# The last 64 features of two token slots flipped in one TensorE operation, with rows, weights and the opening laid out for it

### What does this kernel compute?

```python
# x (2, 4096, 192), weight_gen (2, 4096, 8 heads, 7 taps); all fp32
w = softmax(weight_gen, axis=-1)
out = np.einsum('bshk,bskhg->bshg', w, x_unf)      # 7-tap causal convolution, 24 features a head
x = out.reshape(8192, 192)

h = x @ w_in                                       # 192 -> 2048
P = a[0] + a[1]*h + a[2]*h**2 + a[3]*h**3
Q = 1.0 + np.abs(b[0])*np.abs(h) + np.abs(b[1])*h**2
x = (P / (Q + 1e-06)) @ w_out                      # 2048 -> 192

xn = x / np.sqrt(np.mean(x*x, axis=-1, keepdims=True) + 1e-06) * rms_g
g, val = xn @ w_gate, xn @ w_val                   # 192 -> 1536, twice
return (silu(g) * val) @ w2_out                    # 1536 -> 192
```

### What was edited?

The rows to be flipped are laid out flat: the 128 a features of the four slots first, then the 64 b features of the four slots. For this the features are chosen by heads: the first 16 of each head's 24 are the a part, the last 8 the b part, and the rows of `w_in` are loaded in that order. A flip of two slots' b features takes one transpose of 128 columns; ScalarE and VectorE then work the b part in two pieces of 64x256, which cross between partition halves. The doubled columns are gone. The warm-up has 13 matmuls, on a tile that VectorE zeroes. The opening lists of all engines are new; block 1 has five tap tiles in place of four.

```diff
-WARM = 20
+WARM = 13
...
-        conv = sb("conv", [P, SLOTS, D + DB])
+        conv, flat = sb("conv", [P, SLOTS, D]), sb("flat", [P, ROW])
...
+        G, GA = D // H, DA // H
+        def firsts(tile, d=DA):
+            return tile[:, 0:SLOTS * DA].rearrange("p (a d) -> p a d", d=d)
+        def lasts(tile, d=DB):
+            return tile[:, SLOTS * DA:ROW].rearrange("p (a d) -> p a d", d=d)
...
+        w_heads = w_in.rearrange("(h g) f -> h g f", g=G)
-            ([w_in[0:DA, 0:EARLY]], up1_a[:, 0:EARLY], up1_ah[:, 0:EARLY], up1_al[:, 0:EARLY]),
-            ([w_in[DA:D, 0:EARLY]] * 2, up1_b[:, 0:EARLY], up1_bh[:, 0:EARLY], up1_bl[:, 0:EARLY]),
+            ([w_heads[:, 0:GA, 0:EARLY]], up1_a[:, 0:EARLY], up1_ah[:, 0:EARLY], up1_al[:, 0:EARLY]),
+            ([w_heads[:, GA:G, 0:EARLY]] * 2, up1_b[:, 0:EARLY], up1_bh[:, 0:EARLY], up1_bl[:, 0:EARLY]),
...
+        def pairs(tile):
+            return tile.rearrange("p (b s t) -> p b s t", b=2, s=2)
+        def stacked(bank_):
+            return bank_[:, 0:2 * P].rearrange("p (b t) -> p b t", b=2)
...
 # GpSimd, the last tap added
-                    pool.tensor_tensor(conv_twice, conv[:, :, DA:D], product[:, :, DA:D], ALU.add)
-                    pool.tensor_tensor(conv_rows, conv_rows, product, ALU.add).then_inc(conv_ready, 1)
+                    wait(pool, xt_ready, blk * 2)
+                    pool.tensor_tensor(firsts(flat, GA)..., done[:, :, :, 0:GA], rows[:, :, :, 0:GA], ALU.add)
+                    pool.tensor_tensor(lasts(flat, G - GA)..., done[:, :, :, GA:G], rows[:, :, :, GA:G], ALU.add)
...
 # ScalarE, high part (xn_high alike)
-                act.activation((x_ah, x_b)[part][:, :], x_bank(blk, part), ACT.Copy)
+                    last = stacked(x_bank(blk, 1))
+                    act.activation(pairs(x_b)[0:DB, :, 0, :], last[0:DB], ACT.Copy)
+                    act.activation(pairs(x_b)[0:DB, :, 1, :], last[DB:P], ACT.Copy)
...
 # VectorE: block 0's products, in two instructions each; low part (xn_low alike)
-                dve.tensor_tensor(by_slot(FIRST[n]), slot_heads(rows_of(k)), slot_heads(taps_of(k, 0)), ALU.mult)
+                dve.tensor_tensor(firsts(FIRST[n], GA), rows[:, :, 0:GA], taps[:, :, 0:GA], ALU.mult)
+                dve.tensor_tensor(lasts(FIRST[n], G - GA), rows[:, :, GA:G], taps[:, :, GA:G], ALU.mult)
-                    dve.tensor_tensor(x_b[DB:P, :], x_bank(blk, 1)[DB:P, :], x_b[DB:P, :], ALU.subtract)
+                    dve.tensor_tensor(pairs(x_b)[DB:P, :, 1, :], last[DB:P], pairs(x_b)[0:DB, :, 1, :], ALU.subtract)
+                    dve.tensor_tensor(pairs(x_b)[DB:P, :, 0, :], last[0:DB], pairs(x_b)[0:DB, :, 0, :], ALU.subtract)
...
 # TensorE, transposes of blocks 2 on, and of the normalised rows
-                for j in range(SLOTS):
-                    done = pe.transpose(out_bank[:, j * P:(j + 1) * P], rows[:, j, part * DA:(part + 1) * DA], ident[:, :])
+                if part == 0:
+                    for j in range(SLOTS):
+                        done = pe.transpose(out_bank[:, j * P:(j + 1) * P], rows[:, j * DA:(j + 1) * DA], ident[:, :])
+                else:
+                    for n in range(SLOTS // 2):
+                        done = pe.transpose(out_bank[:, n * P:(n + 1) * P], rows[:, SLOTS * DA + n * P:SLOTS * DA + (n + 1) * P], ident[:, :])
 # TensorE, flip and add of blocks 0 and 1
-                for j in range(SLOTS):
-                    for half in range(0, P, DB):
-                        done = pe.matmul(x_bank(blk, 1)[half:half + DB, j * P:(j + 1) * P], rows[:, j, DA:D], ident[:, :], ...)
+                for n in range(SLOTS // 2):
+                    done = pe.matmul(x_bank(blk, 1)[:, n * P:(n + 1) * P], rows[:, SLOTS * DA + n * P:SLOTS * DA + (n + 1) * P], ident[:, :], ...)
...
-            pe.wait_ge(consts, 3)
+            pe.wait_ge(warm, 1)
             for n in range(WARM):
-                pe.matmul(bank[XPOSE_BANK[0]][:, 0:P], ident[:, :], ident[:, :], start=True, stop=True)
+                pe.matmul(bank[XPOSE_BANK[0]][:, 0:P], seed[:, 0:P], seed[:, 0:P], start=True, stop=True)
+            pe.wait_ge(consts, 3)
```

More of the change, by code:

```diff
@@ L82 @@
 PE_OPENING = opening("""
[L83 to L92, removed]
@@ L103 @@
-up1 14 2 < xnx 0 1, down1 3 2, up1 15 2 < xnx 1 1, down1 4 2, xpose 0 3 < up1 12 2, down2 11 0, down1 5 2,
-xpose 1 3 < up1 13 2, gate 0 1 < up1 14 2, down1 6 2, gate 1 1 < up1 15 2, down1 7 2, gate 2 1 < xpose 1 3,
-value 0 1 < xpose 0 3, gate 3 1 < gate 0 1,
+up1 0 0, up1 1 0, up1 2 0, up1 3 0, up1 4 0 < up1 0 0, up1 5 0 < up1 1 0, up1 6 0 < up1 4 0, tap 0 1,
+up1 7 0 < up1 5 0, up1 8 0 < up1 2 0, tap 1 1, up1 9 0 < up1 6 0, tap 2 1, tap 3 1, up1 10 0 < up1 7 0,
+up1 11 0 < up1 3 0, tap 4 1, down1 0 0, tap 5 1, tap 6 1, up1 12 0 < up1 9 0, up1 13 0 < up1 11 0,
@@ new lines @@
+up1 14 0 < up1 10 0, up1 15 0 < up1 8 0, down1 1 0, down1 2 0, down1 3 0, down1 4 0, down1 5 0, down1 6 0,
+down1 7 0, down1 8 0, down1 9 0, up1 0 1 < up1 12 0, up1 1 1 < up1 14 0, up1 2 1 < up1 15 0, up1 3 1 < up1 13 0,
+down1 10 0, up1 4 1 < up1 0 1, up1 5 1 < up1 1 1, down1 11 0, down1 12 0, down1 13 0, down1 14 0,
+up1 6 1 < up1 4 1, down1 15 0, up1 7 1 < up1 5 1, up1 8 1 < up1 2 1, up1 9 1 < up1 6 1, xnx 0 0 < up1 7 1,
+down1 0 1, down1 1 1, xnx 1 0 < up1 8 1, down1 2 1, up1 10 1 < xnx 0 0, up1 11 1 < up1 3 1, up1 12 1 < up1 9 1,
@@ new lines @@
+down1 3 1, down1 4 1, down1 5 1, up1 13 1 < up1 11 1, up1 14 1 < up1 10 1, up1 15 1 < xnx 1 0,
+xpose 0 2 < up1 12 1, down1 6 1, down1 7 1, xpose 1 2 < up1 13 1, gate 0 0 < up1 14 1, value 0 0 < xpose 0 2,
+gate 1 0 < up1 15 1, gate 2 0 < xpose 1 2, gate 3 0 < gate 0 0, value 1 0 < gate 1 0, up1 0 2 < value 0 0,
+up1 1 2 < gate 3 0, down2 0 0, down1 8 1, down2 1 0, down1 9 1, gate 4 0 < gate 2 0, up1 2 2 < value 1 0,
+value 2 0 < up1 0 2, value 3 0 < up1 1 2, up1 3 2 < gate 4 0, down1 10 1, down2 2 0, up1 4 2 < value 2 0,
@@ new lines @@
+gate 5 0 < up1 2 2, up1 5 2 < value 3 0, down1 11 1, down2 3 0, down1 12 1, up1 6 2 < up1 4 2,
+value 4 0 < up1 3 2, down1 13 1, value 5 0 < gate 5 0, up1 7 2 < up1 5 2, gate 6 0 < value 4 0, down2 4 0,
+down1 14 1, down2 5 0, down1 15 1, value 6 0 < value 5 0, gate 7 0 < up1 6 2, gate 8 0 < up1 7 2,
+up1 8 2 < value 6 0, value 7 0 < gate 6 0, up1 9 2 < gate 7 0, down2 6 0, gate 9 0 < value 7 0,
+gate 10 0 < up1 8 2, up1 10 2 < gate 8 0, value 8 0 < up1 9 2, value 9 0 < gate 9 0, value 10 0 < gate 10 0,
@@ L106 @@
+down2 7 0, down1 0 2, down2 8 0, gate 11 0 < up1 10 2, up1 11 2 < value 9 0, down1 1 2, value 11 0 < value 8 0,
+down1 2 2, up1 12 2 < value 11 0, xnx 0 1 < gate 11 0, down1 3 2, down2 9 0, down1 4 2, xnx 1 1 < value 10 0,
+up1 13 2 < up1 11 2, down1 5 2, down2 10 0, up1 14 2 < xnx 0 1, xpose 0 3 < up1 12 2, up1 15 2 < xnx 1 1,
+down2 11 0, xpose 1 3 < up1 13 2, down1 6 2, gate 0 1 < up1 14 2, down1 7 2, gate 1 1 < up1 15 2,
+value 0 1 < xpose 0 3, gate 2 1 < xpose 1 3, gate 3 1 < gate 0 1,
 """)
@@ L119 @@
[L119 to L123, removed]
+linear 0 0, linear 1 0, piece 4 0, linear 2 0, linear 3 0, table 0 0, linear 4 0, abs 0 0, linear 5 0, root 0 0,
@@ new lines @@
+abs 1 0, square 0 0, root 1 0, square 1 0, linear 6 0, abs 2 0, root 2 0, piece 5 0, linear 7 0, linear 8 0,
+linear 9 0, square 2 0, piece 6 0, abs 3 0, root 3 0, linear 10 0, linear 11 0, abs 4 0, root 4 0, square 3 0,
+square 4 0, exp 0 2, abs 5 0, linear 12 0, piece 7 0, piece 8 0, linear 13 0, root 5 0, square 5 0, linear 14 0,
+abs 6 0, x_high 0 1, x_high 1 1, root 6 0, linear 15 0, square 6 0, linear 0 1, linear 1 1, abs 7 0, linear 2 1,
+root 7 0, linear 3 1, square 7 0, piece 9 0, abs 0 1, abs 1 1, root 0 1, square 0 1, linear 4 1, linear 5 1,
@@ new lines @@
+root 1 1, square 1 1, linear 6 1, abs 2 1, root 2 1, ss 0 0, linear 7 1, linear 8 1, square 2 1, linear 9 1,
+abs 3 1, root 3 1, square 3 1, xn_high 0 0, xn_high 1 0, linear 10 1, linear 11 1, abs 4 1, linear 12 1,
+root 4 1, abs 5 1, linear 13 1, linear 14 1, linear 15 1, x_high 0 2, root 5 1, square 4 1, x_high 1 2,
+silu 0 0, square 5 1, silu 1 0, abs 6 1, abs 7 1, silu 2 0, silu 3 0, linear 0 2, root 6 1, linear 1 2,
+root 7 1, square 6 1, exp 0 3, silu 4 0, linear 2 2, linear 3 2, linear 4 2, linear 5 2, square 7 1, abs 0 2,
@@ L124 @@
+silu 5 0, abs 1 2, root 0 2, square 0 2, root 1 2, square 1 2, linear 6 2, linear 7 2, silu 6 0, ss 0 1,
+abs 2 2, abs 3 2, silu 7 0, linear 8 2, linear 9 2, silu 8 0, silu 9 0, silu 10 0, linear 10 2, root 2 2,
+square 2 2, root 3 2, silu 11 0, linear 11 2, square 3 2, abs 4 2, linear 12 2, root 4 2, xn_high 0 1,
+xn_high 1 1, abs 5 2, root 5 2, linear 13 2, linear 14 2, linear 15 2, y 0 0, x_high 0 3,
 """)
 DVE_OPENING = opening("""
-horner 0 0, horner 1 0, horner 2 0, horner 3 0, horner 4 0, horner 5 0, qy 0 0, py 0 0, horner 6 0, horner 7 0,
@@ L138 @@
-xn 0 1, horner 8 2, horner 9 2, horner 10 2, glu 8 0, glu 9 0, glu 10 0, glu 11 0, qy 2 2, qy 3 2, horner 11 2,
-py 2 2, newton 2 2,
```

(153 more changed lines are left out.)

31 lines of the change are left out of this document (removed).

### Where does the old version spend its time?

One profiled execution on the slowest core, in us unless ns is written; L12 is line 12 of the kernel. 1 busy time (PEld: TensorE's weight loads), 2 busy tenths in 40 slices (PEclk: granted clock), 3 DMA queues, 4 the chain that ended last, 5 costly groups with the idle time before them and its releaser, 6 DMA issues.

```text
span 1404.9 us, 21113 instructions
## 1 busy us (share of the span) xinstructions
PE 1380.4 (98%) x7352; PEld 1241.0 (88%) x7352; DVE 1164.4 (83%) x1523; ACT 1078.3 (77%) x1456; POOL 398.1 (28%) x287
## 2 busy tenths in 40 slices
PE   9968999999999999999999999999999999999999
PEld 7757889898989989999899998989998999998988
DVE  7999989889888888889788888888888888888622
ACT  5987978887787987878887787888778797787521
POOL 4353342413233240423314133240423324000000
PEclk9988999999999999999999999999999999999999
DMA  9200000000100000000000100000000000000000
GB/s 253 70 0 32 1 32 13 32 13 1 43 0 31 11 31 11 0 31 11 31 11 0 42 0 31 11 31 11 0 31 11 31 12 1 12 1 1 12 12 12
DMA packets 13261, 32.43 MB, mean 23 GB/s; under 512 B 1703, under 2 KB 7717, under 8 KB 13217
## 3 DMA queue, kind: packets, MB, share of 16 engines
q1 hardware_dynamic: 12480, 31.65, 7.1%
q10 hardware_dynamic: 736, 0.20, 0.1%
HBM read 25.55 MB, written 6.29 MB: 23 GB/s over the span
## 4 chain that ended last, share of the span: by engine, by line
PE 91%; DVE 5%; ACT 3%; issue 1%; POOL 0%; ACTq 0%; POOLq 0%; DVEq 0%
PE dn L898 39%; PE bank L887 10%; PE bank L888 10%; PE bank L889 10%; PE bank L892 10%; PE bank L893 10%; PE bank L907 2%; DVE den L814 1%; DVE num L819 1%; DVE num L806 1%; DVE num L825 1%; DVE num L803 1%; ACT num L656 1%; PE bank L993 1%; ACT den L654 0%
## 5 line engine op out<-in xcount | busy, mean ns | idle before, releaser
L898 PE MATMUL dn<-dn_w,num 128*128 128x192 f32 x2048 | 375.6, 328 | 8.4 <-DVE num L825 8.4
L898 PEld LDWEIGHTS dn<-dn_w,num 128*128 128x128 f32 x2048 | 341.1, 191 | 15.5 <-DVE num L825 10.0
L654 ACT ACTIVATE den<-bank,coef 128x512 f32<-128x512 f32 x256 | 175.9, 687 | 163.5 <-PE bank L893 153.8
L898 PE MATMUL dn<-dn_w,glu 128*128 128x192 f32 x1536 | 279.6, 326 | 0.0
L898 PEld LDWEIGHTS dn<-dn_w,glu 128*128 128x128 f32 x1536 | 255.0, 190 | 4.1
L803 DVE TENSOR_TENSOR num<-num,bank 128x512 f32<-128x512 f32 x256 | 174.8, 683 | 91.5 <-ACT num L656 90.2
L819 DVE SCALAR_TENSOR_TENSOR num<-num,coef,seed 128x1024 f32<-128x1024 f32 x128 | 164.9, 1288 | 49.0 <-ACT seed L677 48.5
L656 ACT ACTIVATE num<-bank,coef 128x512 f32<-128x512 f32 x256 | 200.0, 781 | 0.0
L850 DVE TENSOR_TENSOR glu<-glu,bank 128x512 f32<-128x512 f32 x192 | 131.1, 683 | 79.5 <-PE bank L893 77.1
L601 POOL TENSOR_TENSOR conv<-conv,prod 128x768 f32<-128x768 f32 x70 | 128.3, 1833 | 230.9 <-DVE den L814 111.9
L804 DVE SCALAR_TENSOR_TENSOR den<-den,coef,bank 128x512 f32<-128x512 f32 x256 | 189.9, 742 | 0.0
(11 more groups left out here) (126 smaller groups left out, 2029.8 us busy)
## 6 DMA issues: line engine op xcount, KB each, us to landing
x_in<-in_x_dram SPq DMA_DIRECT2D x14, 960.0 KB
out_dram<-y_out SPq DMA_DIRECT2D x15, 384.0 KB, 2.3
w_blk<-in_weight_gen_dram SPq DMA_DIRECT2D x14, 112.0 KB, 2.0
dn_w<-in_moe_w_out_dram SPq DMA_DIRECT2D x1, 1536.0 KB, 12.7
dn_w<-in_moe_w_out_dram SPq DMA_DIRECT2D x1, 1152.0 KB, 18.2
num<-in_moe_w_in_dram SPq DMA_DIRECT2D x2, 384.0 KB, 6.1
num<-in_moe_w_in_dram SPq DMA_DIRECT2D x4, 192.0 KB, 6.0
x_in<-in_x_dram SPq DMA_DIRECT2D x1, 768.0 KB
```

The source lines that it names most:

```text
L654: act.activation(chunk(den, c % 8), h, ACT.Abs, scale=B_RAW[:, 1:2])
L898: done = pe.matmul(banks[:, j // 2, j % 2 * D:(j % 2 + 1) * D], acts[:, j * P:(j + 1) * P], w, start=first and j % 2 == 0, stop=last, skip ...
```

### How long did it take before?

| what | value |
|---|---|
| median of 3 runs | 1404.58 us (1403.9 to 1405.78) |
| the profiled execution: its own time, its span | 1406.7 us, 1404.9 us |
| TensorE busy | 1380.4 us (98%) |
| VectorE busy | 1164.4 us (83%) |
| ScalarE busy | 1078.3 us (77%) |
| GpSimd busy | 398.1 us (28%) |
| chain that ended last | TensorE 91%, VectorE 5%, ScalarE 3% |

### What was expected?

TensorE was taken to bound the kernel from about 160 us, VectorE and ScalarE before. The sum was 1404.6 - 7.8 (transposes) - 3 (opening) = 1393.8 us; predicted 1393.5 us, range 1387 to 1399.

### Faster or slower?

The edit hardly moved the run time (-0.26%).

| kernel | median us (lowest to highest), runs | ratio to before, 95% interval |
|---|---|---|
| before | 1405.18 (1403.9 to 1406.44), 11 | 1 |
| changed | 1401.58 (1399.68 to 1403.83), 11 | 0.9974 (0.9966 to 0.9983) |

The account below looks back on a forecast made before the run.

Parts of the forecast that it names:

- the full stretch: From about 160 us, where TensorE never rests; 56 transposes fewer at 0.14 us each were to save 7.8 us.
- A shorter warm-up and shorter flips: At the very start: flips of six matmuls, about 1.6 us, make the a part ready at 15.3 us, 3.3 us sooner.
- the 18.6 us: In the kernel before, the time at which five flips of about 2.1 us, following the warm-up without a gap, end.
- The opening keeps about 3 us of this: Before 160 us: of the 3.3 us by which the a part comes sooner, about 3 us stay as gain.
- the split products: At the start on VectorE: seven split products delay it, and the flips that follow, by about half a microsecond.
- The new lists: The new order lists were to give or take a few microseconds around the sum of 1393.8 us.
- The rival: Opening: TensorE, already idling 7 us in 20, drops to the lower clock for longer; 1409 us, chance of slower 0.02.
- The loss of 15 us: Opening: what the lower TensorE clock with badly placed VectorE list entries would cost, giving 1409 us.

### Why was the prediction wrong?

The main cause of the measured outcome: **the load of the first layer's weights by heads keeps the DMA engines only half as busy, and that costs 6 to 7 us in the opening.** Its source pattern has the 8 heads as its slowest dimension, the outermost one of the pattern. In the changed kernel the share of the DMA engines at 8 to 12 us is 0.48, before it was 0.91. With the rows loaded in their own order and all else as changed, the kernel took 1395.11 us and not 1401.58. With rows interleaved and 16 as the slowest dimension it took 1394.82 us, and interleaved with 8 it took 1402.14 us. (In these three kernels, and in the next one, features and rows of weights do not belong together; only their times count.) The load by heads alone, put into the kernel before, made it 3.8 us slower (ratio 1.0027, 1.0016 to 1.0038). The Trainium skill, in "DMA: Bandwidth & Descriptors", section "Why a DMA increments its semaphore by 16 and not by 1", says that a transfer is spread over the largest number of DMA engines up to 16 that divides the slowest dimension on both sides; for 8 heads against 128 partitions that is 8. The traces agree: at 8 to 12 us the shares are 0.39 to 0.49 in the five kernels with 8, and 0.81 to 0.91 in the three with 16 or more. And for the same 31.65 MB the five have 12408 packets on the load queue and the three 12480, which is 8 packets fewer for each of the nine transfers of these weights.

How the late load costs time: the third piece of the weights arrives at 15.5 us, and ScalarE, working in order, holds the flipped `x` behind it by 0.8 us. The transfer of block 1's `x`, issued behind the weights, holds GpSimd for 5.6 us, so that the first tap product of block 1 starts at 28.1 us and not at 22.1 us as with a slowest dimension of 16. Its products then fall on VectorE's instructions with two SBUF inputs, and both are stretched: VectorE's from 1.2 or 1.3 us to between 1.7 and 2.1 us, GpSimd's 512-column product from 1.11 to 2.10 us. VectorE sets the pace there: against the kernel with 16 as the slowest dimension it starts a run of eight instructions 1.85 us later and takes 3.2 us longer over it, together 5.0 of the 5.5 us between the two traces. The Trainium skill, in "SBUF — State Buffer", section "Who interferes with whom", has this case: a VectorE instruction with two SBUF inputs contends with a GpSimd instruction that reads SBUF; the trace agrees, and VectorE's instructions that read PSUM, 0.74 us each, were not stretched at all.

Point by point:

- *Each transpose taken away from the full stretch saves its time, 56 x 0.14 = 7.8 us.* Right. A block's period fell from 83.65 to 83.15 us, 0.127 us per transpose, 56 x 0.127 = 7.1 us. The smaller extra instructions of ScalarE and VectorE were hidden in their slack, as forecast: TensorE stayed busy for 85.00 of 85 us.
- *A shorter warm-up and shorter flips bring the a part of block 0's `x` (128 of its 192 features) 3.3 us sooner, at 15.3 us.* Right in the time itself: it came at about 15.45 us, and the first up projection started 2.4 us sooner, at 17.73 us. But the 18.6 us from which the gain was counted belong to an execution with a slow warm-up (7.68 us for 20 matmuls, 1406.7 us in all). With the by-heads load alone in the kernel before the same 20 took 6.16 us and the a part was ready at 17.07 us, which leaves 1.6 us of the 3.3.
- *The opening keeps about 3 us of this.* This is the step that failed. It priced the warm-up, the flips and the split products, and gave the load by heads no price at all, as if the same bytes took the same time in whatever order they are read. At the medians 3.6 us were measured, and the full stretch alone gave 7.1; so the opening lost 3.5 us where a gain of 3 was forecast. With a slowest dimension of 16 and all else alike the kernel took 1394.82 us and the one before, beside it, 1405.03: 10.2 us less, so there the opening kept 10.2 - 7.1 = 3.1 us, and the whole forecast of 1393.5 us would have missed by 1.3 us. The size of the term holds once the load is put right. That these 3.1 us come from the earlier flips is not shown: the order lists changed too, and almost half of the 3.3 us was no gain against a median execution, so part of the agreement is luck.
- *The new lists may give or take a few microseconds.* They were not the cause of the loss: with the old opening order the changed kernel took 1403.67 us, and 1401.58 us with the new one. Both had the late load; what the new order is worth with a prompt load was not tried.
- *The rival: TensorE, with less work in the opening, falls to its lower clock for longer.* It did happen. The granted clock of the six stretches of 20 us from 0 to 120 us was 0.97, 0.77, 0.91, 1.00, 0.83 and 0.83, where it had been 1.00, 1.00, 1.00, 0.83, 1.00 and 0.74. With (1 - clock) x 2 as the share spent at 1.2 GHz this is 27.6 us in place of 17.2. But it was not the main cause. Three of the five executions with the rows in their own order had the same mean clock over the whole execution as most of the changed kernel's, 0.990 or 0.991; their median is 1396.27 us, and that of the changed kernel's eight at this clock is 1401.24 us: 5.0 us apart at an equal clock. The other two, at 0.994, took 1394.28 and 1394.37 us, so the clock goes with another 1 to 2 us. With 20 warm-up matmuls in place of 13 the early fall went and the median was 1.5 us lower, but within the uncertainty (0.9964, 0.9951 to 0.9976, against 0.9974, 0.9966 to 0.9983). The loss of 15 us did not come.

### What carries over to other kernels?

When a diff reorders what a DMA reads, look at the size of the slowest dimension of its pattern before anything else: the bytes and the length of the runs can be the same and the DMA engines only half as busy. Here a slowest dimension of 16 in place of 8 was enough. In an opening a late transfer costs in two ways: it holds the engine that works in order behind it, and it moves one engine's work onto another's busiest stretch. And look whether the profiled execution is a typical one before a gain of 3 us is read from it.

### What did the runs show of the hardware?

- Interleaved rows of `w_in`, each still read in runs of at least 2 KB, load as fast as rows in order: 1394.82 and 1395.11 us with intervals that overlap. A slowest dimension of 8 instead of 16 moved the DMA share at 8 to 12 us from 0.87 to 0.49, the rate from 196 to 158 GB/s, and the packets of the load queue from 12480 to 12408.
- A collision of GpSimd and VectorE stretches both: 1.11 to 2.10 us for one, 1.22 to 2.13 us for the other, where they overlap at 35 to 38 us.
- An fp32 transpose of 128 columns costs 0.127 us of a full TensorE (four fewer a block, 83.65 to 83.15 us), though the profile gives one of them a length of 0.27 us.
- The same 20 warm-up matmuls at the start took 7.68 us in one trace and 6.16 us in another, both at a granted clock of 1.00.
